# The second matrix's loads on GpSimd's queue, ahead of its accumulating transfers

### What is the reference?

```
w = exp(weight_gen - max(weight_gen));  w = w / (sum(w) + 1e-9)       # over the 7 taps
conv[b,s,h,:] = sum_k w[b,s,h,k] * x_pad[b,s+k,h,:]                   # 6 zero rows ahead of x
h = conv.reshape(16384, 192) @ w_in
g = h / (1 + exp(-h))
out = g @ w_out
```

### Which lines change?

The eight loads of the second matrix (a main and a remainder part of each of four pieces) leave SyncE's program. GpSimd issues all eight as the first work of its program, ahead of its wait for the first rounding. SyncE's other loads keep their order.

```diff
@@ SyncE @@
-            def load_w_out(n):
-                c = slice(n * PIECE, (n + 1) * PIECE)
-                sp.dma_start(w_out_raw[:, c, :].rearrange("p c d -> p (c d)"),
-                             w_out_main[:, c.start * P:c.stop * P]).then_inc(w_out_loaded[n], 16)
-                sp.dma_start(w_out_rem_raw[:, c, :].rearrange("p c d -> p (c d)"),
-                             w_out_rem_cols[:, c.start * REM:c.stop * REM]).then_inc(w_out_loaded[n], 16)
...
-            load_w_out(0)
             load_w_in(sp, 1)
-            load_w_out(1)
             load_w_in(sp, 2)
             load_x(1, 1)
-            load_w_out(2)
             load_w_in(sp, 3)
-            load_w_out(3)
@@ GpSimd @@
+            def load_w_out(n):
+                c = slice(n * PIECE, (n + 1) * PIECE)
+                pool.dma_start(w_out_raw[:, c, :].rearrange("p c d -> p (c d)"),
+                             w_out_main[:, c.start * P:c.stop * P]).then_inc(w_out_loaded[n], 16)
+                pool.dma_start(w_out_rem_raw[:, c, :].rearrange("p c d -> p (c d)"),
+                             w_out_rem_cols[:, c.start * REM:c.stop * REM]).then_inc(w_out_loaded[n], 16)
...
+            for n in range(PIECES):
+                load_w_out(n)
             split_in(0)
             split_out(0)
             split_in(1)
```

### What did one profiled run look like?

The page is one execution under the profiler, slowest core; times in us unless marked ns, Lnnn a source line. Parts: engine busy times, 40 slices in busy tenths (PEclk is TensorE's granted clock), DMA queues, the critical chain, the costliest instruction groups (busy, mean ns, idle before and its releaser), DMA issues.

```text
span 1188.9 us, 15261 instructions
## 1 busy us (share of the span) xinstructions
PE 1170.2 (98%) x5296; PEld 974.1 (82%) x5296; DVE 875.8 (74%) x1263; ACT 651.2 (55%) x1165; POOL 10.8 (1%) x16
## 2 busy tenths in 40 slices
PE   5999999999999999999999999999999999999998
PEld 4988888888888888888888888888888888888886
DVE  6987867787776877767777677787778777687743
ACT  6665556555565645656555565555656456564553
POOL 3000000000000000000000000000000000000000
PEclk9999999999999999999999999999999999999999
DMA  8210000100001010010100101000010100100000
GB/s 235 66 40 33 14 26 32 40 31 30 9 31 39 31 39 13 18 39 31 39 31 1 38 31 39 31 13 26 31 39 31 39 8 23 39 31 13 14 1 26
DMA packets 15601, 40.06 MB, mean 34 GB/s; under 512 B 1905, under 2 KB 4577, under 8 KB 15585
## 3 DMA queue, kind: packets, MB, share of 16 engines
q1 hardware_dynamic: 13664, 36.30, 8.9%
q0 software_dynamic: 1472, 2.62, 1.2%
q10 hardware_dynamic: 448, 0.92, 0.2%
HBM read 24.62 MB, written 12.58 MB: 31 GB/s over the span
## 4 chain that ended last, share of the span: by engine, by line
PE 97%; DMA 1%; ACT 0%; DVE 0%; POOL 0%; issue 0%; DVEq 0%
PE out_a L310 10%; PE out_a L312 10%; PE out_a L311 10%; PE h_bank L294 10%; PE out_b L314 10%; PE out_b L313 10%; PE h_bank L295 10%; PE h_bank L300 10%; PE h_bank L301 10%; PE h_bank L296 10%; DMA w_in_rem<-w_rem_raw 1%; DMA w_out_low<-w_out_raw 1%; DMA gen<-in_gen_lanes 0%; POOL w_in_low L266 0%; ACT w_in_rem L387 0%
## 5 line engine op out<-in xcount | busy, mean ns | idle before, releaser
L377 ACT ACTIVATE g_full<-h_bank 128x512 f32<-128x512 f32 (+1 forms) x528 | 309.1, 585 | 508.4 <-PE h_bank L301 508.2
L534 DVE TENSOR_TENSOR g_low<-g_full,g_high 128x512 fp32r<-128x512 f32 (+1 forms) x528 | 353.3, 669 | 302.2 <-ACT g_high L378 300.4
L378 ACT ACTIVATE g_high<-h_bank 128x512 fp32r<-128x512 f32 (+1 forms) x528 | 307.0, 581 | 0.0
L294 PE MATMUL h_bank<-x_high,w_in_high 128*128 128x512 f32 (+1 forms) x528 | 202.2, 383 | 3.3 <-DMA w_in_rem<-w_rem_raw 3.3
L310 PE MATMUL out_a<-g_high,w_out_high 128*128 128x512 f32 (+1 forms) x528 | 202.3, 383 | 1.2 <-DMA w_out_low<-w_out_raw 1.2
L295 PE MATMUL h_bank<-x_high,w_in_low 128*128 128x512 f32 (+1 forms) x528 | 202.0, 383 | 0.0
L300 PE MATMUL h_bank<-x_low,w_in_high 128*128 128x512 f32 (+1 forms) x528 | 202.0, 383 | 0.0
L301 PE MATMUL h_bank<-x_low,w_in_rem 128*128 128x512 f32 (+1 forms) x528 | 202.0, 383 | 0.0
L313 PE MATMUL out_b<-g_high,w_out_rem 128*128 128x512 f32 (+1 forms) x528 | 202.0, 383 | 0.0
L314 PE MATMUL out_b<-g_low,w_out_rem 128*128 128x512 f32 (+1 forms) x528 | 202.0, 383 | 0.0
L296 PE MATMUL h_bank<-x_high,w_in_rem 128*128 128x512 f32 (+1 forms) x528 | 202.0, 383 | 0.0
(11 more groups left out here) (48 smaller groups left out, 648.7 us busy)
## 6 DMA issues: line engine op xcount, KB each, us to landing
x_win<-in_x_lanes SPq DMA_DIRECT2D x31, 528.0 KB, 3.4
out_lanes<-rows_out SPq DMA_DIRECT2D x32, 384.0 KB, 2.3
gen<-in_gen_lanes SPq DMA_DIRECT2D x16, 224.0 KB, 3.4
w_out_raw<-in_w_out_main SPq DMA_DIRECT2D x4, 256.0 KB, 5.3
w_in_low<-w_in_raw POOLq DMA_DIRECT2D x4, 256.0 KB, 5.8
w_out_low<-w_out_raw POOLq DMA_DIRECT2D x4, 256.0 KB, 6.7
w_in_raw<-in_w_in_main SPq DMA_DIRECT2D x3, 256.0 KB, 5.6
w_rem_raw<-in_w_in_rem SPq DMA_DIRECT2D x6, 128.0 KB, 6.5
```

Of the source, the lines that this page charges most:

```text
L294: nc.tensor.matmul(h, w_in_high[:, cols], xh[:, 0, n], start=True, stop=False)
L377: nc.scalar.activation(g_full[:, c % RING, n], h, ACT.Silu)
L534: nc.vector.tensor_tensor(g_low[:, s, n], g_full[:, s, n], g_high[:, s, n].bitcast(F32), ALU.subtract).then_inc(g_low_ready, 1)
```

### How long did it take before?

| what | before |
|---|---|
| time, median of 3 runs | 1190.96 us (1190.27 to 1191.07) |
| the profiled execution's own time | 1190.97 us |
| span of its profile | 1188.9 us |
| TensorE busy | 1170.2 us, 98% |
| VectorE, ScalarE, GpSimd busy | 74%, 55%, 1% |
| chain that ended last: TensorE | 97% |
| chain that ended last: DMA | 1% |
| granted TensorE clock | 1.00 |
| DMA, mean over the span | 34 GB/s |

### What was expected?

TensorE was taken to bound the kernel, with gain only in the start-up. 0.5 us of the first wait plus 1.5 us of the others made 2.0 us, less 0.5 us for queue order: 1189.5 us, range 1187.5 to 1193.5.

### What happened to the run time?

About level: a run takes 0.15% more time than it did.

| what | before | after |
|---|---|---|
| time, median of 20 runs each | 1190.84 us (1190.27 to 1191.33) | 1192.54 us (1191.89 to 1193.48) |
| the profiled execution's own time | 1190.97 us | 1193.12 us |
| span of its profile | 1188.9 us | 1191.1 us |
| VectorE's first wait for the window of x | 0.20 us | 4.50 us |
| start of the convolution | 7.43 us | 11.56 us |

The changed kernel is slower by 1.70 us, a ratio of 1.0015 with a 95% interval of 1.0009 to 1.0021. TensorE waits nowhere behind 40 us in either trace, so the whole difference lies in the start-up.

The account below looks back on a forecast made before the run.

Parts of the forecast that it names:

- What bounds the kernel: Whole kernel: TensorE's lines fill 97% of the chain that ended last; it hardly waits after about 30 us, so gain is small.
- The accumulating transfers land sooner, and their waits can go: Start-up: TensorE's three waits for accumulating transfers, 1.29, 2.04 and 1.18 us, 4.51 us in all, may vanish.
- ScalarE's chain takes part of it back: First unit: ScalarE runs only some 0.7 us ahead of TensorE's need, so about 1.5 of 3.22 us can be won.
- Slack in the first 5 us: Start-up: DMA engines loaded to only 0.62 in the first 5 us, so about 1.5 MB of loads move into that slack.
- Delay of softmax, convolution and first product, 0.8 us: Start-up: gen and x window share engines with the moved loads, 0.8 us delay; 0.5 us of the first wait gained.
- 0.5 us off for the order in GpSimd's queue: GpSimd's queue: transfers held in order behind 1.5 MB of loads take 0.5 us off the 2.0 us gain.
- The strongest way to slower: Start-up: gen, x and first matrix's first piece 3 us later, nothing recovered, about 1193.5 us; slower by over 0.2%: chance 0.23.

### Why was the prediction wrong?

The prediction was 1189.5 us, 1.5 us faster than the 1190.96 us that were known; measured were 1192.54 us against 1190.84 us, 1.70 us slower. The main cause: 1.5 MB of loads, handed to the DMA engines from 1.3 us on, delay loads that the start-up needs at once. What ended last were the seven small halo loads of the first window (18 KB each, the 6 rows ahead of each lane's first). The last of them took 6.3 us to land in place of 2.3 us, the convolution started at 11.56 us in place of 7.43 us, and TensorE's first product at 20.91 us in place of 17.55 us. Only 1.29 us of that came back. With a quarter and a half of the loads moved, the convolution started at 8.66 and 9.94 us, and the kernel took 1191.10 and 1192.09 us, against 1190.57 us with none; the quarter's 0.53 us is not clear of the noise.

The halo loads are not the whole of it. The first piece of the first matrix was late by the same cause: its accumulating transfer landed at about 19.4 us in place of 17.4 us, so by an estimate from the changed kernel's trace about 2 us of the 3.36 us would have stayed with the halo loads on time. With the halo loads taken out the kernel took 1189.93 us and the convolution started at 7.36 us, but SyncE's other loads were then issued 4.7 to 4.9 us earlier too, and the transfer landed by 17.7 us. No run kept everything else and made the halo loads alone punctual.

- **What bounds the kernel** (TensorE, with the change acting only in the start-up): right. Behind 40 us TensorE waits nowhere in either trace.
- **The accumulating transfers land sooner, and their waits can go** (three waits, 4.51 us): the waits shrank to two, 0.41 and 0.52 us, but not for the reason given where it mattered first. The transfer that the first product needs landed about 2 us later, and its wait of 1.29 us went only because TensorE came later still. The second piece's did land sooner, at 22.7 us (15.92 + 6.8) in place of 23.0 us (14.31 + 8.7).
- **ScalarE's chain takes part of it back** (only about 1.5 us of the later 3.22 us to be won): right in kind and nearly in size. New waits for g_low (the low part of the hidden values, which VectorE makes from what ScalarE wrote), 0.41, 0.44 and 0.15 us, took their place, and 1.29 us were won.
- **Slack in the first 5 us** (the DMA engines at 0.62): misread. That mean hid two halves: in the first 2.5 us the engines are at 0.30 before and 0.24 after the change, and from 2.5 to 5 us they were at 0.95 already. The room that there was lay at 5 to 7.5 us (0.61), and the halo loads landed in it.
- **Delay of softmax, convolution and first product, 0.8 us**: this is the term that failed. The prediction had the first product 0.5 us sooner (a wait of 1.29 us less this delay). The convolution came 4.13 us late and the first product 3.36 us, as the wait of 1.29 us went and the warm-up products took 0.53 us longer. The step took the gen load and the window as the loads in danger; gen came 0.17 us sooner and the 384 KB of the window in 4.1 us as before. Both are issued before the first moved load (0.74 and 0.76 us against 1.27 us). The halo loads are issued one after another until 5.9 us, when the engines are full, and the prediction did not part them from the window's large load. The row of the window's wait before the change, 0.20 us, said that this load had no slack.
- **0.5 us off for the order in GpSimd's queue**: this cost is not on the changed kernel's path, since the first product waits for no transfer; the transfer itself took 8.0 us in place of 7.5 us. In a variant in which GpSimd held its loads back until the first window was there, the convolution was on time (7.38 us), but the first product waited 4.91 us for an accumulating transfer that took 10.3 us, and the kernel took 1193.53 us. Whether the order in the queue or the full engines did it is open.
- **The strongest way to slower** (gen, x and the first matrix's first piece come 3 us late, about 1193.5 us): this was the case in the main. x came 4.13 us late, through its halo loads; the remainder of the first piece held ScalarE's rounding up by 1.6 us; gen was on time; and 1.29 us were recovered, where nothing was expected to be.

Which queue carries the loads made no difference that mattered: with the moved loads on SyncE's queue and the halo loads on GpSimd's, the halo loads still took up to 5.6 us, the convolution started at 10.13 us, and the kernel took 1192.66 us in a single execution. The Trainium skill, in "DMA: Bandwidth & Descriptors", section "Issuing engines are not separate DMA queues", says that transfers from any engine run on the same 16 DMA engines and interleave there. The trace agrees: all three queues moved data from 6 to 10 us, 1.09, 0.21 and 0.11 MB.

How the engines divide their time between a full queue and one with small transfers is not settled by these runs. The section "Queues, rings and completion order" of the same page of the Trainium skill says that each engine takes turns between the queues that have work, a whole packet at a time, and that a packet holds typically 9 to 17 descriptors. No run here shows these turns: from 6 to 10 us the profile counts 354 packets for GpSimd's queue and 173 for SyncE's, with 1.09 and 0.11 MB, and does not say when each had work waiting. The bytes ahead are not all of the delay either. Behind eight small transfers of 0.1 MB in all, in place of the 1.5 MB, the convolution started 1.8 us late in place of 4.1 us, so the count has a part beside the bytes, and no run here takes them fully apart.

### What carries over to other kernels?

Before loads are moved to an earlier place, look in short stretches for when the DMA engines have room, and list the transfers that are issued after the new place, or only just before it, and are waited for with no time to spare. In this kernel a small one there was late by 4 us behind 1.5 MB, and the convolution still by 2.7 us with the two groups' queues exchanged. While the DMA engines are full, something comes last, and it should be what is used last; to hold the moved loads back until the window was there was not enough, as they then delayed the accumulating transfer. Look for the chain that would end last next, too: here a second one stood 1.5 us behind the first. A wait of 0.2 us in a row is no sign that a load is harmless; it has no slack.

### What did the runs show of the hardware?

With the DMA engines full, a load issued at about 5 us took about as long at 18 KB as at 256 KB: 6.3 us for the last halo load of the changed kernel, 6.4 us for a main load of the second matrix issued at 4.6 us, where the same halo load took 2.3 us with room. Loads issued at other times took other times: 3.8 us for gen, issued at 0.74 us, and 8.3 us for a remainder load of the first matrix issued at 11.5 us.

TensorE's clock fell behind two of the longest waits of the start-up. In the variant in which GpSimd waits for the window, TensorE idles for 4.91 us up to 20.95 us; the granted clock of its stretches goes to 0.61 and 0.50 (half, 1.2 of 2.4 GHz), and is back at 1.00 from 25 us on:

```profile
15.00:17.50 2.50, 1.04 (x5) 0.53 (x3) 0.55 (x2) 2.50 (x6) 1.73 (x3) 1.00 1.05 316
17.50:20.00 2.50, 0.00 (x0) 0.00 (x0) 1.45 (x3) 0.45 (x1) 2.10 (x3) 0.61 1.08 311
20.00:22.50 2.50, 1.55 (x7) 1.58 (x8) 0.00 (x0) 0.10 (x1) 0.00 (x0) 0.50 1.10 302
22.50:25.00 2.50, 2.50 (x14) 2.50 (x13) 1.36 (x3) 2.50 (x7) 0.00 (x1) 0.53 0.92 188
```

The products there follow each other at about 0.21 us in place of 0.12 us. With one sixteenth of each load ahead of the wait, a shorter idle time did the same:

```profile
20.69 0.58 PE L299 MATMUL h_bank<-x_high,w_in_high 128*128 128x256 f32 x1 [2.70 <-ACT x_high L376]
...
17.50:20.00 2.50, 0.49 (x3) 0.06 (x1) 0.00 (x0) 2.50 (x6) 1.53 (x3) 1.00 1.07 262
20.00:22.50 2.50, 1.81 (x8) 1.79 (x9) 1.45 (x3) 0.89 (x3) 2.29 (x3) 0.53 1.12 194
22.50:25.00 2.50, 2.50 (x13) 2.50 (x13) 1.36 (x3) 2.50 (x8) 0.15 (x1) 0.50 0.96 220
25.00:27.50 2.50, 2.50 (x15) 2.50 (x15) 1.84 (x5) 2.50 (x9) 2.49 (x3) 0.60 0.68 117
```

After the waits of 2.04 us before the change and of 2.60 us without the halo loads, the clock stayed at 1.00. So the length of the wait alone does not tell these cases apart: 2.60 us kept the clock and 2.70 us did not.
